# Grouping the result matmuls of a pair into one run, and moving one pair's multiplies and splits, in an attention and two-layer kernel

**Profile.** The page is one execution under the profiler, slowest core; times in us unless marked ns, Lnnn a source line. Parts: engine busy times, 40 slices in busy tenths (PEclk is TensorE's granted clock), DMA queues, the critical chain, the costliest instruction groups (busy, mean ns, idle before and its releaser), DMA issues.

```text
span 1693.8 us, 25850 instructions
## 1 busy us (share of the span) xinstructions
PE 1678.3 (99%) x10248; PEld 1473.4 (87%) x10248; DVE 814.2 (48%) x1272; ACT 499.8 (30%) x853; POOL 304.5 (18%) x244
## 2 busy tenths in 40 slices
PE   7999999999999999999999999999999999999999
PEld 6888888888888888888889999999999999999998
DVE  5556455555556454544343444344435345344434
ACT  4433332323332323322331132232232224123222
POOL 4343223222313120001201021020021002102000
PEclk9999999999999999999999999999999999999999
DMA  8125233332323240001275445445445444544541
GB/s 330 63 107 170 87 133 113 104 121 90 130 84 130 87 139 25 25 0 63 87 293 223 168 179 207 174 178 201 174 159 220 173 169 177 205 173 146 196 173 37
DMA packets 42097, 241.86 MB, mean 143 GB/s; under 512 B 4032, under 2 KB 4032, under 8 KB 30656
## 3 DMA queue, kind: packets, MB, share of 16 engines
q1 hardware_dynamic: 41472, 240.14, 39.1%
q10 hardware_dynamic: 576, 1.05, 0.2%
HBM read 193.99 MB, written 47.19 MB: 142 GB/s over the span
## 4 chain that ended last, share of the span: by engine, by line
PE 98%; DVE 1%; ACT 0%; issue 0%; DMA 0%; DVEq 0%
PE banks L782 64%; PE banks L872 31%; PE banks L753 1%; PE banks L736 1%; PE banks L744 1%; DMA qk_in<-in_qk 0%; PE banks L804 0%; DVE rowsum L570 0%; DVE expd L576 0%; ACT expd L391 0%; DVE rowsum_eps L572 0%; DVE expd L563 0%; DVE rowmax L559 0%; ACT x_hi L516 0%; DVE value L626 0%
## 5 line engine op out<-in xcount | busy, mean ns | idle before, releaser
L872 PE MATMUL banks<-x_op,ring 128*128 128x384 f32 x3024 | 539.9, 335 | 0.6 <-ACT first_product L460 0.5
L872 PEld LDWEIGHTS banks<-x_op,ring 128*128 128x128 f32 x3024 | 528.4, 188 | 8.2 <-ACT first_product L460 1.1
L782 PE MATMUL banks<-act_hi,weights 128*128 128x512 f32 x1152 | 356.7, 391 | 0.0
L782 PE MATMUL banks<-x_hi,weights 128*128 128x512 f32 x1136 | 353.4, 392 | 0.7 <-DVE act L606 0.7
L782 PE MATMUL banks<-wo,a_ring 128*128 128x512 f32 x1296 | 308.0, 391 | 0.0
L782 PEld LDWEIGHTS banks<-wo,a_ring 128*128 128x128 f32 x1296 | 242.2, 188 | 48.0
L782 PEld LDWEIGHTS banks<-act_hi,weights 128*128 128x128 f32 x1152 | 215.0, 188 | 45.0
L620 DVE TENSOR_TENSOR u<-first_product,banks 128x384 f32<-128x384 f32 x144 | 79.8, 554 | 355.7 <-PE banks L872 355.0
L782 PEld LDWEIGHTS banks<-x_hi,weights 128*128 128x128 f32 x1136 | 210.8, 188 | 44.3 <-DVE act L606 0.9
L782 PE MATMUL banks<-act_lo,weights 128*128 128x512 f32 x576 | 224.3, 389 | 0.0
L782 PE MATMUL banks<-x_lo,weights 128*128 128x512 f32 x568 | 221.2, 389 | 0.0
(11 more groups left out here) (63 smaller groups left out, 1013.0 us busy)
## 6 DMA issues: line engine op xcount, KB each, us to landing
ring<-gv_scratch SPq DMA_DIRECT2D x72, 1792.0 KB, 7.3
gv_scratch<-prep_parts SPq DMA_DIRECT2D x24, 896.0 KB, 4.5
qk_in<-in_qk SPq DMA_DIRECT2D x36, 512.0 KB, 5.4
y_scratch<-stage SPq DMA_DIRECT2D x9, 1024.0 KB, 4.9
y_in<-y_scratch SPq DMA_DIRECT2D x6, 1536.0 KB, 6.8
raw<-in_w SPq DMA_DIRECT2D x16, 512.0 KB, 10.6
v_rows<-in_v SPq DMA_DIRECT2D x32, 256.0 KB, 4.2
out<-z_rows SPq DMA_DIRECT2D x5, 1536.0 KB, 11.3
```

The costliest lines, as they stand in the source:

```text
L782: last = nc.tensor.matmul(dst, stationary, moving, start=start and j == 0, stop=stop and j == 2)
L872: last = nc.tensor.matmul(dst, w_parts[:, a, :], x_parts[:, b, :], start=BEGINS[j] and k == 0 and i == 0, stop=k == KH - 1 and i == 2, ski ...
```

**Starting point.**

| what | us |
|---|---|
| time, median of 3 | 1695.95 |
| profiled execution, its own time | 1695.6 |
| its span in the profile | 1693.8 |
| PE busy | 1678.3 (99%) |
| PEld busy (weight loads) | 1473.4 (87%) |
| DVE busy | 814.2 (48%) |
| ACT busy | 499.8 (30%) |
| POOL busy | 304.5 (18%) |

**Reference program.**

```python
x = chunked_attention(q, k, v)          # 8 x 8 heads x 576 x 64, softmax within chunks of 64
x = x.transpose(0, 2, 1, 3).reshape(4608, 512)
h = x @ w_in                            # 512 -> 2048
x = elu(h) @ w_out                      # 2048 -> 512
gate = sigmoid(x @ w_gate)              # 512 -> 1536
z = (gate * (x @ w_val)) @ w_out2       # 1536 -> 512
```

**Patch.** TensorE now makes all fourteen products of a pair, then all twelve groups of the previous pair's result. In ScalarE and VectorE the rounding and splitting of results 2 and 3 no longer wait for the next pair's products; they stand at the end of their own pair. Exceptions are the last pair of a span (except of the last span), as before, and now pair 0 of span 0: their multiplies and splits stand between the next pair's sums, with splits 2 and 3 between its value sums. GpSimd may begin the next span's four sums at the first product of pair 1. A sigmoid of one column, which loads the sigmoid table, follows the last exponential of the first layer.

```diff
@@ gpsimd
                 if span > 0:
-                    pool.wait_ge(product_done, 2 * NOPS * (FP * (span - 1) + 1) + NOPS + 1)
+                    pool.wait_ge(product_done, 2 * NOPS * (FP * (span - 1) + 1) + 1)
...
-                if span > 0:
-                    pool.wait_ge(product_done, 2 * NOPS * (FP * (span - 1) + 2) + NOPS + 1)
@@ scalar, moe1_tile
                         elu_exp_step(tile, f)
+                        if last and f == FB1 - 1:
+                            nc.scalar.activation(table_probe[:, :], identity[:, 0:1], ACT.Sigmoid).then_inc(table_in, 1)
@@ scalar, moe2_span
+                    deferred, late = new_ops or first and p == 0, p == (1 if first else 0)
                     copy_first_product(n, 0)
-                    if p > 0:
-                        round_a(n - 1, p - 1, 2)
                     act.wait_ge(product_done, 2 * NOPS * n + 3)
                     nc.scalar.activation(gates[:, 0, :], product(2), ACT.Sigmoid).then_inc(act_read, 1)
-                    if p > 0:
-                        round_a(n - 1, p - 1, 3)
                     for i in range(1, 4):
-                        if p == 0 and not first:
-                            round_a(n - 1, FP - 1, i)
+                        if late:
+                            round_a(n - 1, (p - 1) % FP, i)
                         gate(n, i)
...
                     round_a(n, p, 0)
-                    if p < FP - 1 or last:
-                        round_a(n, p, 1)
+                    if not deferred:
+                        for i in range(1, 4):
+                            round_a(n, p, i)
@@ vector, moe2_span
-                    late = p == 0 and not first
+                    deferred, late = p == FP - 1 and not last or first and p == 0, p == (1 if first else 0)
+                    before = (p - 1) % FP
...
                     if late:
-                        split_a(n - 1, FP - 1, 1)
+                        split_a(n - 1, before, 1)
...
-                    else:
-                        split_a(n - 1, (p - 1) % FP, 2)
-                        split_a(n - 1, (p - 1) % FP, 3)
                     dve.wait_ge(act_read, 3 * n + ACT_READ[7])
                     add_product(u2[:, :], first_product, n, 8)
+                    if late:
+                        split_a(n - 1, before, 2)
                     dve.wait_ge(product_done, 2 * NOPS * n + 10)
                     nc.vector.tensor_tensor(value[:, 0, :], gates[:, 0, :], product(9), ALU.mult).then_inc(dve_read, 1)
+                    if late:
+                        split_a(n - 1, before, 3)
                     add_product(u3[:, :], first_product, n, 10)
...
-                    if p < FP - 1 or last:
+                    if not deferred:
                         multiply(n, 1)
                         split_a(n, p, 0)
                         multiply(n, 2)
                         multiply(n, 3)
-                        split_a(n, p, 1)
+                        for i in range(1, 4):
+                            split_a(n, p, i)
@@ tensor, moe2_span
-                        for k in range(6 * w, 6 * w + 6):
-                            if p > 0:
-                                z_part(span, p - 1, k, first)
-                            elif not first:
-                                z_part(span - 1, FP - 1, k, isinstance(span, int) and span == 1)
+                    for k in range(12):
+                        if p > 0:
+                            z_part(span, p - 1, k, first)
+                        elif not first:
+                            z_part(span - 1, FP - 1, k, isinstance(span, int) and span == 1)
```

More of the change, by code:

```diff
@@ L545, in _ @@
             moe2_span(SPANS - 1, last=True)
-            round_a(FP * SPANS - 1, FP - 1, 2)
-            round_a(FP * SPANS - 1, FP - 1, 3)
             act.wait_ge(z_stored, 16 * (SPANS - 1))
@@ L653, in moe2_span @@
                     if late:
-                        split_a(n - 1, FP - 1, 0)
+                        split_a(n - 1, before, 0)
                     add_product(u3[:, :], first_product, n, 3)
@@ L719, in _ @@
             moe2_span(SPANS - 1, last=True)
-            split_a(FP * SPANS - 1, FP - 1, 2)
-            split_a(FP * SPANS - 1, FP - 1, 3)
             dve.wait_ge(z_stored, 16 * (SPANS - 1))
```

**Forecast.** The prediction took TensorE to bound the kernel where the change acts (chain of waits 98% PE). Its terms, -0.7 + 0.9 + 0.4 = +0.6 us, gave about 1696.5 us, range 1694.6 to 1699.0 us.

**Outcome.** New time over old: 1.0023, so close to no change.

The changed kernel takes 1699.88 us (median of 12 runs, 1699.11 to 1700.62), against 1696.11 us for the kernel before (12 runs): 3.77 us longer, a ratio of 1.0023 with a 95% interval of 1.0015 to 1.0030.

A forecast was written before the change was run, and what follows sets the result against it.

The forecast's parts named there:

- the sign of the rest: Whole kernel: terms -0.7, +0.9 and +0.4 us summed to +0.6 us, slightly slower.
- Joining the 36 of a pair removes two switches that cost nothing.: Second layer on TensorE: a longer run of result matmuls is not cheaper per matmul (0.229 against 0.230 us), so no gain.
- The waits of 0.28 and 0.41 us at the start of pair 1 in span 0: Weight loads at span 0's pair 0/1 boundary: spreading pair 0's multiplies and splits gives back up to 0.7 us.
- VectorE would fall behind by some 0.15 us: Six deferred pairs: an add and an inserted operation, 0.55 us each, per 1.07 us product; 0.9 us more in all.
- GpSimd's sums, falling among pair 1's multiplies and splits: Span 0: four splits delayed 0.87 us each, 3.5 us, of which slack hides all but some 0.4 us.
- The table load: Sigmoid table load, 1.28 us at 863.58 us while TensorE worked on: moving it is worth about nothing.
- The way to the slow side that was named: Late seventh gate delays the following product copy 0.12 us in all 36 pairs: 4.3 us, 1700.3 us; slower by over 0.2%: 12%.

**Why the prediction was wrong.**

The forecast was 0.6 us more than before, about 1696.5 us, in a range of 1694.6 to 1699.0 us; the change cost 3.77 us, at 1699.88 us. The main cause of the 3.77 us is a transfer that came too late once the order of TensorE had changed. In span 0 the load of the weights of pair 1's value products (the fourth block of the ring, three buffers for product weights) is issued at 880.84 us, behind the wait for the first layer's last store and the load of the next input, and lands 11.67 us later. The kernel before filled 4.1 us of that time with 18 result matmuls, and the value products' weight loads then waited for 0.16 us. With all result matmuls behind the value products TensorE stood for 4.81 us in its weight loads, and the 42 matmuls behind the wait took 9.11 us instead of 7.33 us, at a granted clock of 0.61. With that one load issued 5.75 us earlier (875.09 instead of 880.84 us) the changed kernel took 1693.24 us, 6.64 us less and 2.9 us under the kernel before; the same early load in the kernel before changed nothing (1695.86 against 1696.00 us). With TensorE's order alone changed, and all other engines' work as before, the kernel took 1701.11 us. Without the late load the change is a gain: the waits of 0.28, 0.41 and 0.16 us in pair 1 are gone, and from pair 2 to the end the time falls by 1.94 us. So the forecast had the sign of the rest wrong too.

Point by point:

- "Joining the 36 of a pair removes two switches that cost nothing." This step failed: it put the new order of the result matmuls at nothing. It priced a switch by the matmuls on either side of it and didn't ask what the 18 matmuls gave other engines and queues time for. In the kernel before they covered a load that held up the next step for 0.16 us; the waits of PE hardly show that, because there was next to no wait. Without that cover TensorE waited 4.81 us, and the 42 matmuls behind took 1.78 us longer. The switches themselves were not quite free either: a steady pair went from 22.85 to 22.79 us, 0.03 us for each switch saved, and twenty-nine such pairs gave back some 2.0 us. A further 0.33 us came from a wait of TensorE for VectorE in pair 2 of span 0 that went as well, and five pairs with inserted multiplies and splits took 0.4 us more; together this is the 1.94 us between pair 2 and the end.
- The waits of 0.28 and 0.41 us at the start of pair 1 in span 0 would go. They went, 0.69 us as forecast; but this time was handed straight to the ring wait, since the load didn't end earlier. With TensorE's order alone changed the two waits stay and the ring wait is 3.81 us; with the whole change it is 4.5 us.
- VectorE would fall behind by some 0.15 us in each of the pairs in which the multiplies and splits stand between the sums. The size was right: the 84 product matmuls take 14.91 us there against 14.59 us elsewhere, 0.32 us over, where before the 42 gate matmuls took 7.48 us against 7.30 us, 0.18 us over. That is 0.14 us more. Over the five such pairs of spans 1 to 5 it comes to some 0.8 us, of the 0.9 us forecast for six; in the sixth, pair 1 of span 0, no such lag shows: with the ring block early, its products followed one another without a wait.
- GpSimd's sums, falling among pair 1's multiplies and splits, would cost some 0.4 us in span 0. A multiply and a split were blocked, 1.68 and 1.58 us instead of 0.55 us, but TensorE was waiting for the ring in that time. With the sums put back to where they were the time did not fall, it was 1700.98 us, and there TensorE waited 0.99 us for a split that GpSimd held up.
- The table load was said to be worth nothing. That held: from the first product to the one that waits for ScalarE's two copies of first-layer results, past the place where the load stood, the chain takes 12.65 us before and 12.67 us after.
- The way to the slow side that was named, a late gate in all 36 pairs for 4.3 us, has nearly the measured time but is not what happened: 84 product matmuls in a row take 14.58 to 14.63 us in nearly all steady pairs, where the two runs of 42 took 14.60 to 14.68 us. The loss is at one place and is paid once; that the two numbers are near each other is chance.

**What to carry to other kernels.**

Before work is moved away from between two steps, look at what else ends in that time: for every transfer, buffer release and other engine that the later step needs, compare when it is ready with when the step would now begin. A wait of nearly zero (0.16 us here) in front of a step can be the sign of something that only just arrives, and a shorter path in front of the step then only lengthens that wait. Look first at starts and changes of stage, where queues are full and a load sits behind unrelated waits in its issuing engine's order; moving one load ahead of such a wait turned 3.77 us of loss into 2.9 us of gain.

**What the runs showed of the hardware.**

- A wait of TensorE of 3.81 to 4.5 us was followed in three kernels by a stretch of lower granted clock (0.61, 0.65 and 0.64 in the 4 to 5 us behind it), and 42 matmuls took 9.11 and 9.12 us instead of 7.33 us in the two of them that have no other wait there: the wait cost 1.8 us more than its length.
- The late ring load took 11.67 us to land, against a median of 7.3 us for the 72 ring loads of the kernel; while it was under way, beside the load of the next span's input and another ring load, the DMA engines' busy share was 1.02, at 415 GB/s.
- VectorE's operations with both inputs in SBUF were held while a GpSimd operation ran beside them (1.42 to 2.20 us instead of 0.55 us; the two in pair 1 of the changed kernel ended 0.42 us behind it), while its sums with one input in PSUM stayed at 0.55 us in the same stretch. The Trainium skill, page "SBUF — State Buffer", section "SBUF: two separate sides", says that such an operation and a GpSimd operation that reads SBUF lock each other out for the whole instruction; the trace agrees, by these numbers.
